# Splitting the first head's low halves between VectorE and GpSimd, holding back loads, and reordering products at the first expert

## What was changed

At the first pair: GpSimd makes the low parts of the second half of the columns of the first head's keys and queries (a new semaphore `first_low_pool`), and VectorE only those of the first half; GpSimd does this before its projection weights of the second head, whose readiness gets a semaphore of its own (`proj_ready_second`). The fourth projection and the fourth signs of the first head are made before the first score step instead of during the first two steps. The projections of the second head use the banks `ps_o` and `ps_p` twice instead of four banks. ScalarE makes the second head's own queries before the first step and not in step 2. VectorE takes the denominators of the first three steps after the maxima of step 3 and not before. TensorE has 40 instead of 36 filling matmuls at the start and 5 more before the first scores. The loads of the pairs 1 and 2 and of the values wait for the second head's keys, and for its queries.

At the first expert: `turn_early` is finished before `ranks`, `add_late` is called for each bank, and `up` of the first expert makes the products of the first half of the chunks for two groups of columns before it waits for the second half of the rows. Lists of semaphore names are left out below.

```diff
...
 
         XNH_DONE = 3 * C + 1
 
-        first_proj_banks = (ps_o, ps_p, ps_t[0], ps_t[1])
+        first_proj_banks = ((ps_o, ps_p, ps_t[0], ps_t[1]), (ps_o, ps_p, ps_o, ps_p))
 
         def lanes(r):
             return slice(D * r, D * r + D)
...
             for w in (KEYS, QUERIES):
                 for half in range(2):
                     load_first(1, w, half)
+            sp.wait_ge(first_in[2 + KEYS], 32)
             load_qk(1, 1)
             load_v(0, 0)
+            sp.wait_ge(first_in[2 + QUERIES], 32)
             load_qk(2, 0)
             load_v(1, 1)
             sp.dma_start(gain[:], rms_g.rearrange("(c p) -> p c", p=P128),
...
             pool.wait_ge(consts_made, 2)
             pool.wait_ge(filled, 3)
             nc.gpsimd.memset(proj_n[:].bitcast(F32), 0.0).then_inc(blocks_set, 1)
+            pool.wait_ge(cleared, 2)
             pool.wait_ge(blocks_set, 1)
+            for w, (low, high) in enumerate(((k_b, k_a), (q_a, q_b))):
+                part, cols = lanes(w), slice(G, S)
+                pool.wait_ge(first_high, w + 1)
+                if w:
+                    pool.wait_ge(first_low_pool, 1)
+                nc.gpsimd.tensor_tensor(low[0][part, 0, cols], first_raw[part, w, 0, cols],
+                                        high[0][part, 0, cols].bitcast(F32), ALU.subtract).then_inc(first_low_pool, 1)
             pool.wait_ge(proj_split, 3)
             mine, other, cols = lanes(1), lanes(0), slice(32, 32 + 2 * NB)
             for to, of, by in ((proj_w[mine, 1, :, 0, cols], proj_h[mine], 1.0),
...
                                (proj_w[other, 1, QUERIES, 0, cols], proj_l[other, QUERIES], SCALE),
                                (proj_w[other, 1, QUERIES, 1, cols], proj_h[other, QUERIES], SCALE)):
                 op = nc.gpsimd.tensor_scalar(to, of.bitcast(F32), by, 1.0, ALU.mult, ALU.mult)
-            op.then_inc(proj_ready, 1)
+            op.then_inc(proj_ready_second, 1)
             for r in range(2):
                 mine, cols = lanes(r), slice(32 * r, 32 * r + 2 * NB)
                 for part, of in enumerate((proj_h, proj_l)):
...
                 w, half = divmod(m, 2)
                 cols = slice(half * G, half * G + G)
                 if r == 0:
-                    pe.wait_ge(first_low, max(1, m))
+                    pe.wait_ge((first_low, first_low_pool)[half], 1 + w)
                 else:
                     pe.wait_ge(second_low, 2 + 2 * w)
-                    pe.wait_ge(bits_ready, m + 1)
-                    pe.wait_ge(proj_ready, 2)
+                    pe.wait_ge(bits_ready, m + 1 if m < 2 else m + 3)
+                    pe.wait_ge(proj_ready_second, 1)
                 if m == 2:
                     pe.wait_ge(q_own, r + 1)
                 for n, of in enumerate(((k_a, k_b), (q_b, q_a))[w]):
-                    mm = nc.tensor.matmul(first_proj_banks[m][0:D, 0:G], proj_w[:, r, w, n, :], of[0][:, r, cols],
+                    mm = nc.tensor.matmul(first_proj_banks[r][m][0:D, 0:G], proj_w[:, r, w, n, :], of[0][:, r, cols],
                                           start=(n == 0), stop=(n == 1))
                 mm.then_inc(proj_made, 1)
 
...
                     wait(pe, norm_done, 12 * P + 3 * g + 3)
                     if isinstance(P, int) and P == 0 and g == 0:
                         pe.wait_ge(first_norm, 1)
-                        pe.wait_ge(bits_ready, bits_done(0))
+                        pe.wait_ge(bits_ready, 4)
                 for kt in (2 * jj, 2 * jj + 1):
                     u = 6 * g + kt
                     wait(pe, low_ready, 24 * P + u - 1)
...
                     if not s and j == 1:
                         pe.wait_ge(x_done, 4 * LAST_PAIR + 2)
                         turn_rinv(0)
-                    if isinstance(P, int) and P == 0 and j == 0:
-                        project_first(0, 3)
                     if isinstance(P, int) and P == 0 and j in (1, 2, 3, 4):
                         project_first(1, j - 1)
                         if j in (2, 3):
...
                         project_bits(P, par, j)
 
             pe.wait_ge(ident_ready, 1)
-            keep_warm(ps_t[1][:, 0:P128], 36)
+            keep_warm(ps_t[1][:, 0:P128], 40)
             pe.wait_ge(proj_ready, 1)
             pe.wait_ge(cleared, 2)
-            for m in range(3):
+            for m in range(4):
                 project_first(0, m)
+            keep_warm(ps_s[1][:, 1, 0:P128], 5)
             period(0, 0, before=False)
             with pe.Fori(0, 2) as i:
                 P = 2 * i + 1
...
                     nc.tensor.matmul(place_in_first(c)[:, half_cols(half)], rows_in[0][0:HALF, half, c * P128:(c + 1) * P128],
                                      ident[0:HALF, 0:HALF], start=(half == 0 and c % 2 == 0), stop=False)
 
-            def add_late(i):
+            def add_late(i, b):
                 pe.wait_ge(onehot_made, i + 1)
                 pe.wait_ge(late_low, (1, 3)[i])
-                for c in range(C):
+                for c in range(b * C // 2, (b + 1) * C // 2):
                     for part in (late_h, late_l):
                         mm = nc.tensor.matmul(place_in_first(c), part[i][:, c * P128:(c + 1) * P128], onehot[i][:],
                                               start=False, stop=(i == LATE - 1 and c % 2 == 1 and part is late_l))
...
             turn_x2(NT - 1)
             turn_early(0, 2)
             gate_logits(NT - 1, range(C // 2, C))
-            turn_early(2, 6)
+            turn_early(2, 8)
             ranks(NT - 1)
-            turn_early(6, 8)
-            for i in range(LATE):
-                add_late(i)
+            add_late(0, 0)
+            add_late(0, 1)
+            add_late(1, 0)
+            add_late(1, 1)
 
             pe.wait_ge(before_made, NT)
             nc.tensor.matmul(ps_p[:, 0:E], ones_b[:], before_tile_b[:, NT], start=True, stop=False)
...
                 pe.wait_ge(w1_low, 2 * s_ + 2)
                 high, low = (first_rowsT_h, first_rowsT_l) if s_ == 0 else (rowsT_h, rowsT_l)
                 pe.wait_ge(rowsT_high, 2 * s_ + 2 if s_ else 1)
+
+                def place(f):
+                    b, i = divmod(f, CF // HB)
+                    return hid_banks[b][:, i * ROWS:(i + 1) * ROWS]
+
+                def highs(f, chunks):
+                    for c in chunks:
+                        for t, a_ in enumerate((w1_h, w1_l)):
+                            nc.tensor.matmul(place(f), a_[:, side, c, f * P128:(f + 1) * P128], high[:, c, :],
+                                             start=(c == 0 and t == 0), stop=False)
+
+                def lows(f):
+                    for c in range(C):
+                        mm = nc.tensor.matmul(place(f), w1_h[:, side, c, f * P128:(f + 1) * P128], low[:, c, :],
+                                              start=False, stop=(c == C - 1))
+                    return mm
+
+                ahead = range(0, C // 2)
+                if s_ == 0:
+                    highs(0, ahead)
+                    highs(CF // HB, ahead)
+                    pe.wait_ge(rowsT_high, 2)
                 for b in range(HB):
                     wait(pe, hidT_low, HB * (s_ - 1) + b + 1)
                     for i in range(CF // HB):
-                        f = (CF // HB * b + i) * P128
-                        for c in range(C):
-                            if s_ == 0 and f == 0 and c == C // 2:
-                                pe.wait_ge(rowsT_high, 2)
-                            for t, a_ in enumerate((w1_h, w1_l)):
-                                nc.tensor.matmul(hid_banks[b][:, i * ROWS:(i + 1) * ROWS], a_[:, side, c, f:f + P128],
-                                                 high[:, c, :], start=(c == 0 and t == 0), stop=False)
+                        f = CF // HB * b + i
+                        highs(f, range(C // 2 if s_ == 0 and b < 2 and i == 0 else 0, C))
                         if f == 0:
                             pe.wait_ge(rowsT_low, 2 * s_ + 2)
-                        for c in range(C):
-                            mm = nc.tensor.matmul(hid_banks[b][:, i * ROWS:(i + 1) * ROWS], w1_h[:, side, c, f:f + P128],
-                                                  low[:, c, :], start=False, stop=(c == C - 1))
+                        mm = lows(f)
                     mm.then_inc(hid_made, 1)
 
             def down(s_, half, side):
...
                 if n == 0:
                     act.wait_ge(qk_in[par], 16 * (R + par))
                     if R == 2:
-                        act.wait_ge(first_low, 3)
+                        act.wait_ge(first_low, 2)
+                        act.wait_ge(first_low_pool, 2)
                         act.wait_ge(second_low, 4)
                 to = (qk_h, qk_h, raw)[n]
                 nc.scalar.activation(to[par][:, w], raw[par][:, w], ACT.Copy,
...
                     if not s and j == 4:
                         high_last(0)
                     if isinstance(P, int) and P == 0:
```

(20 more changed lines are left out.)

## What the kernel has to compute

```python
# q, k, v: (2, 8, 768, 64); proj: (64, 6)
q_bucket = sum over bits of (q @ proj > 0) * 2**bit          # keys alike
scores = where(q_bucket == k_bucket, q @ k.T / sqrt(64), -1e9)
attn = exp(scores - max) / (sum + 1e-9);  y = attn @ v
x = y as (1536, 512)
xn = x / sqrt(mean(x*x) + 1e-6) * rms_g                     # w_gate, w_val: (512, 1536)
x = (silu(xn @ w_gate) * (xn @ w_val)) @ w_out              # w_out: (1536, 512)
e = argmax(x @ router)                                      # w1: (8, 512, 1024), w2: (8, 1024, 512)
out[token] = gate_w * sigmoid(x @ w_output_gate)[e] * (relu(x @ w1[e]) @ w2[e])
```

## The kernel as it stood

| | |
|---|---|
| median of 3 runs | 759.52 us (759.28 to 759.74) |
| the profiled execution: its own time | 760.22 us |
| the profiled execution: its span | 758.5 us |
| PE (TensorE matmuls) busy | 742.8 us, 98% of the span |
| DVE (VectorE) busy | 477.7 us, 63% |
| ACT (ScalarE) busy | 376.4 us, 50% |
| POOL (GpSimd) busy | 300.9 us, 40% |
| granted TensorE clock, mean | 0.996 |

### One profiled run, no edit

The page is one execution under the profiler, slowest core; times in us unless marked ns, Lnnn a source line. Parts: engine busy times, 40 slices in busy tenths (PEclk is TensorE's granted clock), DMA queues, the critical chain, the costliest instruction groups (busy, mean ns, idle before and its releaser), DMA issues.

```text
span 758.5 us, 13422 instructions
## 1 busy us (share of the span) xinstructions
PE 742.8 (98%) x4556; PEld 678.7 (89%) x4556; DVE 477.7 (63%) x930; ACT 376.4 (50%) x675; POOL 300.9 (40%) x346
## 2 busy tenths in 40 slices
PE   6999999999999999999999999999999999999996
PEld 5889899888889999999999998888899988889985
DVE  8899999999998754344343453336376654565430
ACT  5888888888898511111111123443435444455531
POOL 7778778779888754333334200111110111000111
PEclk9999999999999999999999999999999999999999
DMA  7797697687420131211111031003156757866400
GB/s 216 197 274 230 194 255 200 190 211 207 122 47 29 51 104 42 70 55 41 41 41 41 0 114 68 29 28 140 39 161 203 235 190 239 258 217 203 157 25 23
DMA packets 54677, 98.33 MB, mean 130 GB/s; under 512 B 7042, under 2 KB 21390, under 8 KB 54625
## 3 DMA queue, kind: packets, MB, share of 16 engines
q1 hardware_dynamic: 50390, 87.69, 39.4%
q0 software_dynamic: 2240, 6.31, 2.4%
q10 hardware_dynamic: 1995, 3.65, 2.0%
HBM read 57.99 MB, written 22.89 MB: 107 GB/s over the span
## 4 chain that ended last, share of the span: by engine, by line
PE 87%; DVE 9%; issue 2%; POOL 1%; ACT 1%; POOLq 0%; DVEq 0%; ACTq 0%
PE ps_s L993 13%; PE ps_t L1151 13%; PE ps_s L1231 8%; PE ps_t L993 7%; PE ps_t L946 7%; PE ps_p L1246 6%; PE ps_t L1246 6%; PE ps_s L1236 4%; PE ps_o L993 3%; PE ps_p L993 3%; DVE pT_l L1603 3%; PE ps_s L932 3%; PE ps_s L931 3%; DVE negmax L1583 2%; PE ps_o L961 2%
## 5 line engine op out<-in xcount | busy, mean ns | idle before, releaser
L743 POOL TENSOR_SCALAR probs<-probs,rden,alone 128x768 f32<-128x768 f32 x95 | 93.0, 991 | 32.8 <-DVE rden L1597 32.5
L1603 DVE TENSOR_TENSOR pT_l<-ps_t,pT_h 128x384 fp32r<-128x384 f32 x192 | 97.5, 548 | 3.0 <-ACT pT_h L1306 2.0
L993 PE MATMUL ps_s<-xn,w_h 128*128 128x384 f32 x384 | 97.4, 334 | 0.0
L1296 ACT ACTIVATE probs<-ps_s,negmax 128x768 f32<-128x768 f32 x96 | 87.0, 906 | 18.3 <-DVE negmax L1583 17.5
L1583 DVE TENSOR_REDUCE negmax<-ps_s 128x1 f32<-128x770 f32 x96 | 90.9, 947 | 4.6 <-PE ps_s L932 4.0
L1306 ACT ACTIVATE pT_h<-ps_t 128x384 fp32r<-128x384 f32 x192 | 85.1, 491 | 13.8 <-PE ps_t L946 12.5
L946 PE MATMUL ps_t<-ident,probs 128*128 128x128 f32 x576 | 86.9, 281 | 2.1 <-DVE pT_l L1603 0.9
L1778 DVE TENSOR_TENSOR expert_w<-piece,expert_w 128x2048 fp32r<-128x2048 f32 x32 | 72.6, 2289 | 17.3 <-ACT expert_w L1465 17.2
L872 POOL DMA_INDIRECT out_dram<-rows_out,rows_in x16 | 16.0, 1001 | 168.1 <-ACT rows_out L1495 168.1
L946 PEld LDWEIGHTS ps_t<-ident,probs 128*128 128x128 f32 x576 | 63.4, 141 | 20.2 <-DVE pT_l L1603 8.3
L993 PEld LDWEIGHTS ps_s<-xn,w_h 128*128 128x128 f32 x384 | 69.4, 188 | 0.0
(11 more groups left out here) (286 smaller groups left out, 1687.5 us busy)
## 6 DMA issues: line engine op xcount, KB each, us to landing
piece<-in_moe_w_dram SPq DMA_DIRECT2D x32, 1024.0 KB, 6.0
routed<-filler SPq DMA_DIRECT2D x60, 257.0 KB, 4.8
k_a<-qk_h SPq DMA_DIRECT2D x28, 192.0 KB
rows_in<-routed ACTq DMA_DIRECT2D x7, 481.9 KB, 4.6
rawv<-in_v_dram SPq DMA_DIRECT2D x8, 384.0 KB, 6.0
w_raw<-in_moe_w_gate_dram SPq DMA_DIRECT2D x12, 256.0 KB, 3.0
w_raw<-in_moe_w_val_dram SPq DMA_DIRECT2D x12, 256.0 KB, 3.3
wo_raw<-in_moe_w_out_dram SPq DMA_DIRECT2D x12, 256.0 KB, 2.6
```

Source lines behind the costliest of these rows:

```text
L743: nc.gpsimd.tensor_scalar(pr, pr, rden[:, j:j + 1], alone[:, j:j + 1], ALU.mult, ALU.add).then_inc(norm_done, 4 - own if j % 3 == 1 else 1)
L993: mm = nc.tensor.matmul(unit_banks[tg][w][:, 0:G], a_[par][:, w, c, :], xn_at(tg, part, c), start=(n == 0), stop=(n == 3 * C - 1))
L1296: nc.scalar.activation(probs[:, j].rearrange("p (a n) -> p a n", a=2), third(ps_s[j % 2]), ACT.Exp, bias=negmax[:, j:j + 1], accum_out=psu ...
L1603: nc.vector.tensor_tensor(pT_l[u % 4][:], ps_t[kt % 2][:, 0:G], pT_h[u % 4][:].bitcast(F32), ALU.subtract).then_inc(low_ready, 1)
```

## A guess before measuring

TensorE was taken to bound the kernel nearly everywhere, so time won where it idles lasts. 759.5 - 2.4 (first pair) + 0.5 (late normalizations) - 0.3 (first expert) = 757.3 us, range 756.1 to 758.9.

## Measured

About level: a run takes 0.14% less time than it did.

| | before | after |
|---|---|---|
| median of 20 runs | 759.37 us (758.98 to 760.34) | 758.41 us (758.18 to 758.60) |
| ratio | | 0.9986 (95% interval 0.9981 to 0.9992) |
| profiled execution: own time, span | 760.22 us, 758.5 us | 758.29 us, 756.6 us |

The change takes 0.96 us off the median, 0.14%. The two profiled executions lie 1.93 us apart, twice as far.

What follows compares the result with a forecast made beforehand.

Steps and rivals of the forecast that it cites:

- 2.4 us won: First pair: 4.6 us removed less 2.2 us taken off, so the first transposes start near 21.0 instead of 23.41 us.
- 0.5 us given back: After the first transposes: GpSimd, later by about 1.4 us, makes late normalizations that may return 0.5 us.
- The half-clock stretch: First pair, behind TensorE's wait for queries: 4.40 us at granted clock 0.65 should shrink, 1.4 us less at full clock.
- the premise that TensorE is busy for 12.40 of 12.60 us: From the first transposes on: TensorE is almost always busy, so whatever brings their start forward should count.
- The wait for the second head's own queries: First pair: TensorE's 1.93 us wait is removed, as ScalarE makes these queries early; part of the 4.6 us.
- The low part of 1.27 us on VectorE: First pair, ahead of the first maxima: VectorE's 1.27 us is removed; part of the 4.6 us.
- charged 2.2 us: First pair: second head's low parts start near 12 us, TensorE stands 1.5 to 2 us before the third score step.
- The first expert: Transposes ahead of the ranks fill TensorE's 0.24 us wait, extra high products its 0.23 us wait; 0.3 us counted.
- The strongest way to the other side: First pair: late GpSimd low parts lengthen the half-speed stretch, first transposes after 24 us, 761 us; slower had chance 0.08.

## Afterwards

### Why the direction was right and the gain less than half as large

**The main cause.** The forecast was 2.2 us, 759.5 to 757.3 us. The change gives 0.96 us, 759.37 to 758.41 us, which lies in the range of 756.1 to 758.9 us. It is 0.14%, so what came is the outcome that had a chance of 0.22 (within 0.2%), and not the one that had 0.70. With the part at the first pair alone the kernel took 0.51 us less than before, with the part at the first expert alone 0.56 us less. The excess is all in the first pair, where 1.9 us were counted (2.4 us won, 0.5 us given back) and 0.5 us was there. The main cause is the point from which it was counted. The prediction let the first transposes of the probabilities start near 21.0 us instead of 23.41 us, and they started at 21.16 us. But in an execution with the old first pair and no half-clock stretch they start at 21.56 us already. So 1.85 of the 2.25 us belong to the one profiled execution. That 21.0 us was nearly hit is in part luck, since the terms behind it were off both ways, as told below.

What the change can win at full clock is limited by ScalarE, which is busy for 4.40 of 4.40 us from 19 us on with the old order and with the new one. With two of ScalarE's operations of 0.8 us moved to its idle time, the changed kernel is 0.74 us faster. The old kernel with that move and the second head's own queries made early gains 1.04 us, as much as the whole change, where the queries alone gave 0.11 us.

**The half-clock stretch: the step that was mis-sized first.** The prediction counted 1.4 us for a stretch of 4.40 us at a granted clock of 0.65. It is real where it occurs, but it was taken from a profiled execution of 760.22 us and set against a median of 759.52 us. Of 76 runs of before, 14 took 759.9 us or more, all at a mean clock of 0.996; the other 62 make the median, and all but two of them were at 0.997 or more, as were the profiled executions without such a stretch. The same execution supplied the premise that TensorE is busy for 12.40 of 12.60 us behind it, so that every lead at the first transposes lasts; at full clock the old order has it busy for 11.91 us, and the second transposes wait 0.52 us. From the second transposes on the premise holds: before and after take the same 539.3 and 539.4 us from there to the first expert. The change's 20 runs were all at 758.6 us or less, so the longer runs may be gone with it, but that is not what the medians compare. The sign was there to see: the profiled execution stood 0.7 us above the median of its own kernel.

**The wait for the second head's own queries.** The prediction took TensorE's 1.93 us wait as time on the path. Removed by itself, from the kernel before, it gave 0.11 us: the projection started 1.4 us earlier, and TensorE then waited 1.12 us for ScalarE's exponentials. The wait would have been worth its length only if the engines behind it had been free too, and ScalarE was not.

**The low part of 1.27 us on VectorE.** The prediction took its 1.27 us off ahead of the first maxima and charged 2.2 us, most of it as a wait of TensorE for GpSimd's share, 1.5 to 2 us before the third score step. A cost was rightly expected, but not where and not of that size. GpSimd's low parts for the second head began at 11.26 instead of 10.56 us, not near 12 us, and TensorE's wait right before the third score step was 0.89 us, for ScalarE. The cost fell on VectorE: while GpSimd subtracted, a VectorE operation of 0.18 us took 0.90 us and one of 0.21 us took 0.97 us, and TensorE's first projection was 1.09 us later than before. With all low parts on VectorE the changed kernel is 0.70 us faster. So giving work to the second engine was a loss here, and 0.70 us of what the rest of the change had won went into it. The 1.27 us itself was half collision: the same operation took 0.60 us earlier in that execution, and 0.56 us where it began 0.02 us ahead of GpSimd's and not 0.15 us behind.

**What was to be given back.** The prediction returned 0.5 us for GpSimd's late normalizations. Against the old order at full clock the lead shrinks only from 0.40 us at the first transposes to 0.28 us at the second. The chain there runs over ScalarE's exponentials, high parts and scaling from 19.4 to 23.2 us, not over GpSimd.

**The first expert.** Forecast 0.3 us. The trace shows 0.41 us, 0.11 from the transposes ahead of the ranks and 0.30 from the high products ahead of the wait, and the part alone measured 0.56 us with an interval that includes no change. This step was right in mechanism, and in size as far as the trace shows it.

**Slower was not near.** The strongest way to the other side had the second head's late low parts bring on a longer stretch of half clock. In the profiled execution after the change the granted clock is 1.00 from the start to 36 us.

**Holding back the loads** did nothing that can be measured: without it the changed kernel took 0.10 us less, which is within the scatter.

### What to carry to other kernels

Before a wait or a slow stretch goes into a sum, compare the profiled execution's own time with the median: here it was 0.7 us above, and a slow stretch as in it belonged to about one run in five. Ask of each removed wait which engine is free to use the time; where another engine is busy for the whole stretch, as ScalarE was for 4.40 of 4.40 us, reorder that one's list first, and put its work for later stages into its idle time. Before a two-input subtraction is split between VectorE and GpSimd, measure it on VectorE alone, which was 0.70 us faster here, and look at what stands beside each GpSimd operation: the VectorE operations that took five times their usual time ended with one.

### What the runs showed of the hardware

A GpSimd subtraction of 64x384 elements, 1.00 us, made a VectorE subtraction of 128x24 elements take 0.90 us and a VectorE multiplication of 64x12 elements 0.97 us, where they take 0.18 and 0.21 us in the kernel before. In the other direction a VectorE subtraction of 0.55 us lengthened GpSimd's from 1.00 to 1.27 us. A start 0.15 us behind or 0.02 us ahead of GpSimd's made 1.27 or 0.56 us of the same VectorE subtraction.

The same instructions in the same order ran at a granted TensorE clock of 0.65 and 0.64 from 19.0 to 23.4 us in two executions and of 1.00 in a third. In the two the clock was at 0.50, the lower of its two levels (1.2 of 2.4 GHz), from 19.0 to 21.8 us. TensorE had stood for 1.93 and 1.94 us before, and for 1.65 us in the third. A kernel with the same start had such a stretch from 11 to 14.4 us (0.54), behind waits of TensorE of 1.26 and 1.22 us; the kernel before, with 1.01 and 1.22 us at the same places, kept 1.00 there. Executions with a mean clock of 0.996 took 760.2 us where the others took 759.2 us, so such a stretch costs about 1.0 us.
